# Attention and two MLPs on one core: other score banks and another order of work for the first four attention units

## The diff under test

In the boot, all four units write local scores to banks 0 and 1 and turned probabilities to banks 2 and 3, and each has one bank of its own (4 to 7) for the pooled part and the result. Scores then wait for the masking of the unit before, and from unit 2 on also for all turned queries, whose banks 6 and 7 they take. On VectorE `minima` moves behind `weigh_local` and `weigh_pooled` of the same tick, on ScalarE `take_up` and `split_x_hi` move behind the exponentials. The boot has 34 ticks where it had 31, and two weight blocks are split in it where it was four, so that the splits in the slots run two slots longer and each is made two slots ahead of its use. The steps of the later units keep their ticks.

```diff
-BOOT_TICKS = 31
+BOOT_TICKS = 34
 TURN_SKEW = 3
 BOOT_SKEW = 5
-BOOT_BLOCK_TICKS = (-11, -7, -5, -3)
+BOOT_BLOCK_TICKS = (-17, -12)
 BOOT_BLOCKS = len(BOOT_BLOCK_TICKS)
...
         def alone(u):
             return u < PAIRS
 
-        def base(u):
-            return 3 * (u % 2) if alone(u) else 0
-
-        def turn_k_banks(u):
-            return bank[:, 6:8, 0:HALF] if alone(u) else bank[:, 0:2, 0:HALF]
-
-        def turn_q_bank(u):
+        def p_bank(u):
+            return 2 if alone(u) else 0
+
+        def c_bank(u):
+            return 4 + u if alone(u) else 2
+
+        def turn_bank(u):
             return 6 if alone(u) else 0
-
-        def bank_before(u):
-
-            return max(u - 1, 0) if u <= PAIRS else u
 
         def at_tick(g, boot_tick, tick, skew=BOOT_SKEW):
...
             load_block1(4)
             load_q(5)
-            load_block1(5)
 
             for slot in range(SLOTS):
                 c, f = divmod(slot, F1)
-                if c == 0 and f + 6 < F1:
-                    load_block1(f + 6)
+                if c == 0 and f + 5 < F1:
+                    load_block1(f + 5)
...
                 else:
                     pe.wait_ge(masked, u)
-                    if u == PAIRS:
-                        pe.wait_ge(ptl_taken, PAIRS - 1)
...
             def scores(u):
                 _, h, p = place(u)
-                at = base(u)
                 pe.wait_ge(kp_ready, pair(u) + 1)
                 pe.wait_ge(qp_ready, u + 1)
-                past(pe, ptl_taken, bank_before(u))
-                past(pe, o_taken, bank_before(u))
+                if alone(u):
+                    past(pe, masked, u)
+                    if u >= 2:
+                        pe.wait_ge(q_taken, PAIRS)
+                else:
+
+                    pe.wait_ge(ptl_taken, u)
+                    if u > PAIRS:
+                        pe.wait_ge(o_taken, u)
...
             def turn_local(u):
                 pe.wait_ge(pl_done, u + 1)
-                if not alone(u) and u + 1 < NU:
+                if alone(u):
+                    past(pe, ptl_taken, u)
+                elif u + 1 < NU:
                     pe.wait_ge(q_taken, u + 2)
                 for e in range(2):
                     for w in range(GW):
-                        mm = nc.tensor.transpose(bank[0:WK, base(u) + e, w * WQ:(w + 1) * WQ],
+                        mm = nc.tensor.transpose(bank[0:WK, p_bank(u) + e, w * WQ:(w + 1) * WQ],
...
                 pe.wait_ge(gl_ready, slot + 1)
+                if slot == 0:
+                    pe.wait_ge(o_taken, PAIRS)
...
             def attention(g):
-                for u in at_tick(g, 13, 7):
-                    take_up(u)
-                for u in at_tick(g, 14, 8):
-                    split_x_hi(u)
                 for u in at_tick(g, 12, 6):
                     take_pooled(u)
                 for u in at_tick(g, 11, 6):
@@ -710,6 +709,10 @@
                     exp_local(u)
                 for u in at_tick(g, 8, 3):
                     exp_pooled(u)
+                for u in at_tick(g, 13, 7):
+                    take_up(u)
+                for u in at_tick(g, 14, 8):
+                    split_x_hi(u)
...
                 for u in at_tick(g, 15, 9):
                     split_x_lo(u)
-                for u in at_tick(g, 4, 0):
-                    minima(u)
                 for u in at_tick(g, 8, 3):
                     weigh_local(u)
                 for u in at_tick(g, 9, 4):
                     weigh_pooled(u)
+                for u in at_tick(g, 4, 0):
+                    minima(u)
                 for u in at_tick(g, 1, -4, TURN_SKEW):
                     if leads(u):
```

More of the change, by code:

```diff
@@ L465, in turn_k @@
                     pe.wait_ge(masked, u)
-                dst = turn_k_banks(u)
+                at = turn_bank(u)
                 for w in range(NW):
-                    mm = nc.tensor.transpose(dst[:, w // GW, w % GW * WQ:(w % GW + 1) * WQ],
+                    mm = nc.tensor.transpose(bank[:, at + w // GW, w % GW * WQ:(w % GW + 1) * WQ],
                                              kits[kit(u)]["natk"][:, w, :], ident[0:WQ, 0:WQ])
@@ L477, in turn_q @@
                     pe.wait_ge(masked, u)
-                    if u == PAIRS:
-                        pe.wait_ge(ptl_taken, PAIRS - 1)
                 for w in range(GW):
-                    mm = nc.tensor.transpose(bank[:, turn_q_bank(u), w * WQ:(w + 1) * WQ],
+                    mm = nc.tensor.transpose(bank[:, turn_bank(u), w * WQ:(w + 1) * WQ],
                                              kits[kit(u)]["natq"][:, w, :], ident[0:WQ, 0:WQ])
@@ L486, in scores @@
                 _, h, p = place(u)
-                at = base(u)
                 pe.wait_ge(kp_ready, pair(u) + 1)
                 pe.wait_ge(qp_ready, u + 1)
-                past(pe, ptl_taken, bank_before(u))
-                past(pe, o_taken, bank_before(u))
+                if alone(u):
[6 more added lines that the diff above has]
+                        pe.wait_ge(o_taken, u)
                 def pooled_scores(e):
                     rows = slice(e * D, (e + 1) * D)
-                    return nc.tensor.matmul(bank[0:GH, at + 2, e * G:(e + 1) * G], kits[kit(u)]["pooledq"][rows, :],
+                    return nc.tensor.matmul(bank[0:GH, c_bank(u), e * G:(e + 1) * G], kits[kit(u)]["pooledq"][rows, :],
                                             pooledk[rows, p, :], start=True, stop=True)
@@ L500, in local_scores @@
                     key = keys(u) + WQ * (GW * h + w) - HALO
-                    return nc.tensor.matmul(bank[0:WQ, at + e, w * WK:(w + 1) * WK],
+                    return nc.tensor.matmul(bank[0:WQ, e, w * WK:(w + 1) * WK],
                                             kits[kit(u)]["qT"][rows, w * WQ:(w + 1) * WQ],
@@ L519, in turn_pooled @@
                         to = (2 * e + kh) * GH
-                        mm = nc.tensor.transpose(bank[0:GH, base(u) + 2, to:to + GH],
+                        mm = nc.tensor.transpose(bank[0:GH, c_bank(u), to:to + GH],
                                                  kits[kit(u)]["smp"][:, e, kh * GH:(kh + 1) * GH], ident[0:GH, 0:GH])
@@ L534, in values @@
             def values(u):
-                at = base(u) + 2
+                at = c_bank(u)
                 pe.wait_ge(ptp_taken, u + 1)
@@ L651, in take_k @@
                 dst = kT[:, keys(u):keys(u) + S].rearrange("p (a t) -> p a t", a=2)
-                nc.scalar.activation(dst, turn_k_banks(u), ACT.Copy).then_inc(k_taken, 1)
+                nc.scalar.activation(dst, bank[:, turn_bank(u):turn_bank(u) + 2, 0:HALF], ACT.Copy).then_inc(k_taken, 1)
             def take_q(u):
@@ L656, in take_q @@
                 past(act, sl_ready, before(u))
-                nc.scalar.activation(kits[kit(u)]["qT"][:], bank[:, turn_q_bank(u), 0:HALF], ACT.Copy, scale=-SC)\
+                nc.scalar.activation(kits[kit(u)]["qT"][:], bank[:, turn_bank(u), 0:HALF], ACT.Copy, scale=-SC)\
                   .then_inc(q_taken, 1)
@@ L663, in exp_pooled @@
                 for e in range(2):
-                    done = nc.scalar.activation(kits[kit(u)]["smp"][:, e], bank[0:GH, base(u) + 2, e * G:(e + 1) * G],
+                    done = nc.scalar.activation(kits[kit(u)]["smp"][:, e], bank[0:GH, c_bank(u), e * G:(e + 1) * G],
                                                 ACT.Exp, bias=shift(u)[:, e:e + 1], scale=-1.0 / POOL ** 2,
@@ L679, in take_pooled @@
                 nc.scalar.activation(kits[kit(u)]["ptp"].rearrange("g e h t -> g (e h t)"),
-                                     bank[0:GH, base(u) + 2, 0:4 * GH], ACT.Copy).then_inc(ptp_taken, 1)
+                                     bank[0:GH, c_bank(u), 0:4 * GH], ACT.Copy).then_inc(ptp_taken, 1)
             def take_local(u):
@@ L684, in take_local @@
                 past(act, o_ready, before(u))
-                nc.scalar.activation(kits[kit(u)]["ptl"][:], bank[0:WK, base(u):base(u) + 2, 0:HALF], ACT.Copy)\
+                nc.scalar.activation(kits[kit(u)]["ptl"][:], bank[0:WK, p_bank(u):p_bank(u) + 2, 0:HALF], ACT.Copy)\
                   .then_inc(ptl_taken, 1)
@@ L690, in take_up @@
                 past(act, o_taken, before(u))
-                nc.scalar.activation(kits[kit(u)]["up"][:], bank[:, base(u) + 2, HALF:HALF + GH], ACT.Copy,
+                nc.scalar.activation(kits[kit(u)]["up"][:], bank[:, c_bank(u), HALF:HALF + GH], ACT.Copy,
                                      scale=1.0 / POOL).then_inc(up_taken, 1)
@@ L816, in minima @@
             def minima(u):
-                h, at = place(u)[1], base(u)
+                h = place(u)[1]
                 dve.wait_ge(sl_ready, u + 1)
@@ L821, in minima @@
                 x = kits[kit(u)]["sml"].rearrange("p (e w) c -> p e w c", e=2)[:, :, :, 0:WK]
-                src = bank[0:WQ, at:at + 2, 0:GW * WK].rearrange("p e (w c) -> p e w c", w=GW)
+                src = bank[0:WQ, 0:2, 0:GW * WK].rearrange("p e (w c) -> p e w c", w=GW)
```

(4 more changed lines are left out.)

## The program it belongs to

```python
# q, k, v: (4, 8, 576, 64); Sd = 144
q_d, k_d, v_d = (t.reshape(B, H, Sd, 4, D).mean(axis=3) for t in (q, k, v))
out_d = sm_attn(q_d, k_d, v_d)                 # softmax attention on pooled tokens
out_up = np.repeat(out_d, 4, axis=2)
mask = np.abs(pos[:, None] - pos[None, :]) < 4
out_local = softmax(where(mask, scale * q @ k.T, -1e9)) @ v
x = (out_up + out_local)                       # -> (2304, 512)
h = x @ w_in                                   # 512 -> 2048
x = (s * relu(h) ** 2 + b) @ w_out             # 2048 -> 512
out = ((x @ w_a) * (x @ w_b)) @ w2             # 512 -> 1536 -> 512
```

## The kernel as it stood

| | before |
|---|---|
| median of 3 runs | 1043.62 us (1043.58 to 1043.62) |
| profiled execution | 1043.62 us, span 1041.8 us |
| TensorE matmul busy | 996.1 us (96% of the span) |
| VectorE busy | 448.0 us (43%) |
| ScalarE busy | 389.7 us (37%) |
| TensorE busy in 30 to 40 us, 40 to 50 us | 5.35 us, 5.37 us |
| TensorE busy in 200 to 300 us | 99.26 us |

### Profiler output for the unedited kernel

The page is one execution under the profiler, slowest core; times in us unless marked ns, Lnnn a source line. Parts: engine busy times, 40 slices in busy tenths (PEclk is TensorE's granted clock), DMA queues, the critical chain, the costliest instruction groups (busy, mean ns, idle before and its releaser), DMA issues.

```text
span 1041.8 us, 17676 instructions
## 1 busy us (share of the span) xinstructions
PE 996.1 (96%) x7112; PEld 938.6 (90%) x7112; DVE 448.0 (43%) x874; ACT 389.7 (37%) x983; POOL 59.1 (6%) x72
## 2 busy tenths in 40 slices
PE   5688999999999999999999999999999999999997
PEld 4478999999999999999999899998998998998996
DVE  4577666655656656556555431212112112112111
ACT  3556545454544445454445331212212212212211
POOL 2300121001210012100000000000000000000000
PEclk9989999999999999999999999999999999999999
DMA  8234330111301122101054310100100100100000
GB/s 197 66 116 131 73 89 18 45 42 42 86 20 33 46 52 75 30 20 41 8 173 122 119 57 1 61 1 1 61 1 1 61 2 1 61 1 1 31 1 31
DMA packets 99394, 52.48 MB, mean 50 GB/s; under 512 B 60944, under 2 KB 93424, under 8 KB 99312
## 3 DMA queue, kind: packets, MB, share of 16 engines
q1 hardware_dynamic: 98272, 51.06, 17.5%
q10 hardware_dynamic: 1040, 0.29, 0.1%
HBM read 41.89 MB, written 9.44 MB: 49 GB/s over the span
## 4 chain that ended last, share of the span: by engine, by line
PE 86%; ACT 7%; DVE 3%; issue 2%; DMA 1%; POOL 0%; ACTq 0%; DVEq 0%
PE bank L621 29%; PE bank L591 17%; PE bank L579 17%; PE bank L635 13%; ACT sml L673 2%; PE bank L495 2%; PE bank L501 2%; PE bank L547 2%; PE bank L530 1%; PE bank L540 1%; ACT smp L664 1%; PE bank L481 1%; ACT wx L723 1%; ACT kT L652 1%; PE bank L520 1%
## 5 line engine op out<-in xcount | busy, mean ns | idle before, releaser
L621 PE MATMUL bank<-x_hi,wx 128*128 128x384 f32 x1152 | 305.9, 336 | 6.5 <-DVE x_lo L895 4.0
L579 PE MATMUL bank<-wx 128*128 128x288 f32 x1536 | 231.2, 299 | 3.4 <-DVE wx L861 2.7
L591 PE MATMUL bank<-g_hi,wx 128*128 128x288 f32 x1024 | 232.1, 302 | 0.3 <-DVE o_sb L913 0.3
L621 PEld LDWEIGHTS bank<-x_hi,wx 128*128 128x128 f32 x1152 | 209.3, 188 | 12.0 <-issue 9.1
L579 PEld LDWEIGHTS bank<-wx 128*128 128x128 f32 x1536 | 212.0, 190 | 7.4 <-ACT wx L698 2.9
L621 PE MATMUL bank<-x_lo,wx 128*128 128x384 f32 x576 | 192.9, 335 | 0.0
L591 PEld LDWEIGHTS bank<-g_hi,wx 128*128 128x128 f32 x1024 | 171.5, 188 | 4.3 <-issue 1.0
L952 DVE TENSOR_TENSOR prod<-bank,a_sb 128x384 f32<-128x384 f32 x72 | 40.2, 558 | 306.8 <-ACT a_sb L792 306.8
L591 PE MATMUL bank<-g_lo,wx 128*128 128x288 f32 x512 | 151.6, 296 | 0.0
L792 ACT ACTIVATE a_sb<-bank 128x384 f32<-128x384 f32 x72 | 35.4, 492 | 300.4 <-PE bank L621 300.4
L635 PE MATMUL bank<-wx,p_hi 128*128 128x512 f32 x432 | 134.4, 392 | 0.0
(11 more groups left out here) (61 smaller groups left out, 827.9 us busy)
## 6 DMA issues: line engine op xcount, KB each, us to landing
vnat<-in_v SPq DMA_DIRECT2D x32, 144.0 KB
o_transposed<-o_sb SPq DMA_DIRECT2D x8, 576.0 KB, 3.4
o_raw<-o_transposed SPq DMA_DIRECT2D x6, 768.0 KB, 4.9
out<-y SPq DMA_DIRECT2D x18, 256.0 KB, 2.2
natq<-in_q SPq DMA_DIRECT2D x63, 72.0 KB, 2.1
natk<-in_k SPq DMA_DIRECT2D x31, 144.0 KB, 2.7
vwin<-in_v SPq DMA_DIRECT2D x64, 51.0 KB
raw<-in_moe_w_a SPq DMA_DIRECT2D x12, 256.0 KB, 3.1
```

What stands on the lines that cost most here:

```text
L579: mm = nc.tensor.matmul(HB[:, 0:HALF], wi(w, kd, f), xs(x, c % 2)[:, kd], start=(kd == 0 and j == 0), stop=(kd == KD - 1 and j == 2))
L591: mm = nc.tensor.matmul(ACC[o][:, 0:HALF], wo(w, f, o), g[:, slot % GB, :], start=(f == 0 and j == 0), stop=(f == F1 - 1 and j == 2))
L621: mm = nc.tensor.matmul(dst[:, 0:CH2], wab(w, f, j * KD + kd), x[:, kd, :], start=(kd == 0 and m == 0), stop=(kd == KD - 1 and m == 2))
```

## On the chip

The edit hardly moved the run time (-0.29%).

| | before | changed |
|---|---|---|
| median of 9 runs each | 1043.58 us (1043.12 to 1043.69) | 1040.60 us (1040.50 to 1040.69) |
| ratio | | 0.9971, 95% interval 0.9962 to 0.9980 |
| span of the profiled execution | 1041.8 us | 1038.7 us |
| first up block of the MLP | starts 52.75, ends 58.49 | starts 51.27, ends 54.52 |
| ReLU of slot 0 / slot 3 / slot 14 / slot 15 | 59.20 / 72.62 / 122.50 / 126.83 | 55.30 / 68.36 / 118.24 / 123.79 |

The changed kernel is 3.0 us faster. It is 3.9 us ahead when the first ReLU starts, 4.3 us ahead in slots 3 to 14, and loses 1.2 us between slot 14 and slot 15; what is left, 3.04 us, stays to the end.

A forecast was written before the change was run, and what follows sets the result against it. It took the kernel as TensorE-bound after about 100 us, and before that as a chain through four in-order engines. 2.0 + 0.7 - 0.7 = 2.0 us earlier gave 1041.6 us, range 1039.3 to 1043.8.

The forecast's parts named there:

- The bank wait: Boot, unit 3's scores: a bank per unit removes their wait for unit 1's result, winning less than a microsecond.
- The two splits left in the boot: Boot: each puts 1.22 us of VectorE into the chain, eating most of the gain; scores(4) start as before, near 51 us.
- Three more ticks: First MLP: unit 3 goes ahead of minima(4), the 2.68 us TensorE wait goes, ReLU and second up block come 2.0 us earlier.
- 0.7 us given back by the splits in slots 12 and 13: MLP slots: splits run on in slots 12 and 13, blocks ready only two slots ahead; tight but hardly a stall, 0.7 us lost.
- 0.7 us from a warmer TensorE: Second up block, 3.25 us against 1.75 later: a shorter gap may return some of 1.5 us, counted as 0.7.
- The new order of the steps: Boot, VectorE: unit 1's pooled weighing moves from 30.67 to about 26.7, so values(1) can follow about 1.2 us earlier.
- The way to a slower kernel: Up blocks of slots 2 to 13 wait 0.3 us each for splits, clock stays low as long: 1045.5 us; slower given 0.13.

## Afterwards

### Why the prediction was right on the time, and where it was not

The main cause of the 3.0 us is that the new banks remove the bank waits, which the prediction had put at under 1 us. With the old banks put back and everything else left as changed, the kernel took 1043.4 us, which is the time of before (1043.5 us on that chip); with the new banks it took 1040.6 us. With the old banks TensorE waits twice for VectorE's sum, 0.91 us ahead of unit 2's scores and 2.71 us ahead of unit 3's, which start at 36.64; with the new ones they start at 33.04. The new banks alone, on the kernel before, made it 2.0 us faster (interval 0.8 to 2.8).

This worth belongs to the place of the weight splits. With the old banks, and the two splits moved to ticks at which VectorE waits anyway, the second wait was 0.91 us and the kernel took 1039.9 us, 4.1 us less than before on the same chip (interval 2.6 to 5.2). So the new banks are not the only way to the gain: a good part of what they bring here makes up for a delay that the change's own splits cause.

Point by point:

- **The bank wait, put at less than a microsecond.** This is the step that failed most. The prediction took one wait of 0.91 us, that of unit 3, from the trace of before. Unit 2's scores wait as long there (1.8 us in two waits), and both are in the chain: with the new banks alone unit 3's scores started 1.8 us earlier. The change itself put a split of 1.23 us, with a weighing behind it, ahead of the sum that ends the second wait, and in that company the banks are worth 2.7 us. The Trainium skill says in "PSUM — Partial Sum Buffer", section "Engine vs sequencer instructions", that the queues of ScalarE, VectorE and GpSimd are strictly first in, first out; the traces agree, since a sum whose input was ready at 33.39 started at 35.23, behind the split and the weighing.
- **The two splits left in the boot, said to eat most of what is won, so that the scores of unit 4 start near 51 as before.** They started at 49.52, 1.5 us earlier than before. The splits do sit in the chain: the lead over before fell from 2.7 us at unit 3's scores to 1.5 us at unit 4's. But the lead that they ate from was larger than the prediction had counted.
- **Three more ticks, which put unit 3 ahead of unit 4's minima, so that the wait for x goes and 2.0 us are won.** The wait of 2.68 us did go, and the first up block ended 4.0 us earlier (54.52 against 58.49). But the ticks did not bring that. With 31 ticks again the kernel took 1040.6 us, the same. A wait of 1.23 us for x came back, and the scores of unit 4 started 1.7 us earlier, at 47.79, because its queries no longer stood behind unit 3's values. What the first ReLU follows, by 2.3 us in every run, is ScalarE's exponentials of unit 4, and these started at 52.95 with 34 ticks and at 52.56 with 31. The wait for x was a symptom of how late unit 3 was, and removing it by order only moved it.
- **Fewer splits in the boot.** The prediction gave this no price of its own. With two more splits put back into the boot the ReLU of slot 0 came 2.0 us later, slot 15 was only 0.8 us later, and the kernel took 1041.5 us. So taking the two out is worth 2.0 us at the start and costs 1.2 us at slot 14.
- **0.7 us given back by the splits in slots 12 and 13.** That something is given back was right, the term too small: 1.2 us, lost in one place, where the last split stands ahead of a sum and TensorE waits 1.14 us for it. That blocks are ready only two slots ahead was no loss; at the tightest place the split ends 0.15 us before its use.
- **0.7 us from a warmer TensorE.** The second up block did run in 1.86 us and not in 3.25, and the lead grew to 5.3 us in slot 2. By slot 3 it was 4.3 us again: the next unit's scores waited 1.61 us for VectorE's sum. With 31 ticks that block took 3.25 us again, and slot 3 came no later. The faster clock in this one block was worth nothing. In a later block it can count: with the new banks alone on the kernel before, a third block of 3.01 us (1.86 before) came with a lead that fell from 1.8 to 0.8 us by slot 3.
- **The new order of the steps** was counted as about 1.2 us at unit 1's values. Of that the order brought 0.43 us, and 1.02 us at unit 2's; with the old orders the kernel took 1041.9 us, so they are worth 1.3 us, or 1.0 to 1.1 us in the trace.
- **The way to a slower kernel, splits that hold up the up blocks of slots 2 to 13 by 0.3 us each,** did not come: all up matmuls together wait 0.8 us, for the ReLU. Its price was also added up wrongly. The 1043.6 us of before and twelve times 0.3 us, less the 2.0 us won at the start, make 1045.2 us and not 1045.5.

The predicted 1041.6 us lay 1.0 us above the measured time and inside the range, by terms that were wrong in part: the banks too small by nearly 2 us, the ticks too large by 2 us. That these two errors nearly cancel is luck. The parts undone singly cost 2.8, 1.3, 0.9 and 0 us, together more than the 3.0 us of the whole. They are not independent, and no share of the gain can be given to each.

What stays open is the time of the new banks with the splits in their better places and 34 ticks, and how the 4.1 us of the kernel with the old banks and moved splits divide among the orders, the fewer splits and the ticks.

### What to carry to other kernels

When engines work in program order, the price of a resource wait has to be worked out with the new neighbours of the instruction that ends it, not read from the old trace. Filler work such as a weight split belongs in a place where its engine waits for someone else: with the old banks, moving two splits by three ticks made the trace 3.3 us shorter (span 1041.4 to 1038.1 us), and the new banks with the splits left in place made it 2.7 us shorter (1041.4 to 1038.7 us). Count every wait of the same kind in the chain: here two of 0.9 us made 1.8 us. A wait at a stage's start can be only the place where lateness shows; undo the order that seems to cause it before counting it as a gain.

### What the runs showed of the hardware that was not expected

The granted clock in the records does not always tell how fast matmuls ran at the start of the MLP. This is the busy time by stretch of the changed kernel (the third number from the end is the granted clock):

```profile
50.00:55.00 5.00, 4.95 (x31) 4.42 (x27) 2.79 (x6) 2.31 (x10) 0.00 (x0) 1.00 0.08 18
```

And this is the same stretch of the kernel with 31 boot ticks:

```profile
50.00:55.00 5.00, 3.61 (x15) 2.97 (x14) 3.19 (x7) 2.78 (x12) 0.00 (x0) 0.50 0.00 0
```

One has 1.00 and the other 0.50. Yet twelve 128x288 matmuls, from 51.27, took 3.25 us in the first, as twelve did in the second from 55.34, where 0.50 was granted from 55.3 to 58.6; later on twelve take 1.75 to 1.86 us. By their durations both ran at the lower of the two levels, 1.2 GHz; that is read from the durations alone. The Trainium skill, in "TensorE: Matmul & The Clock Gate", section "Part 1: The HAM clock gate (the "warmup" mystery)", warns that the clock events in a trace can be unreliable on this chip; these runs agree.

GpSimd's weighing of a unit's pooled part takes 0.66 us in most places, and 0.80 us in some. In the kernel before, and with the new banks alone on it, unit 2's took 1.94 us, and in both a weight split of 1.22 us starts on VectorE 0.2 us after it. From the kernel before:

```profile
40.07 1.94 POOL L977 TENSOR_TENSOR smp<-smp,stat 72x288 f32<-72x288 f32 x1 [5.56 <-DVE stat L836]
...
40.27 1.22 DVE L885 TENSOR_TENSOR wx<-stage,wx 128x1024 fp32r<-128x1024 f32 x1
```

In the changed kernel, and with the old banks and the splits moved, no split runs beside it and it takes 0.66 us. Whether this is part of the gain is not shown: no run changes it alone.
